# Reordering a fused sparse attention, MoE and token mixing kernel: the second group's scores, the token copies, theta and one transpose

**Profile.** How to read it: one execution, slowest core, us unless ns; L and a number is a source line. 1 busy time by engine, 2 the same in 40 slices (tenths; PEclk the granted TensorE clock), 3 DMA queues, 4 the chain that set the end, 5 groups by cost and what they waited for, 6 DMA issues and landing times.

```text
span 519.7 us, 9072 instructions
## 1 busy us (share of the span) xinstructions
PE 506.5 (97%) x3428; PEld 412.3 (79%) x3428; DVE 254.8 (49%) x611; ACT 202.6 (39%) x394; POOL 221.2 (43%) x186
## 2 busy tenths in 40 slices
PE   7998999999999999999999999999999999999997
PEld 6777877777778788878777888788888888788886
DVE  3788734436352444545456666573436541832223
ACT  1778554455445235352535455453322120500000
POOL 3115552832345748584848587664504111000000
PEclk9899999999999999999999999999999999999999
DMA  9977979442223454353456999997647755776661
GB/s 175 180 170 157 214 141 232 77 130 82 80 84 128 130 148 140 104 141 102 141 135 144 284 277 297 250 295 272 256 106 227 195 173 158 226 251 202 191 209 45
DMA packets 189059, 90.30 MB, mean 174 GB/s; under 512 B 148120, under 2 KB 172952, under 8 KB 187288
## 3 DMA queue, kind: packets, MB, share of 16 engines
q1 hardware_dynamic: 174754, 75.28, 56.9%
q10 hardware_dynamic: 13462, 11.82, 7.4%
q0 software_dynamic: 800, 2.62, 1.3%
HBM read 70.12 MB, written 19.14 MB: 172 GB/s over the span
## 4 chain that ended last, share of the span: by engine, by line
PE 80%; DVE 7%; DMA 6%; issue 2%; SPq 2%; ACTq 1%; ACT 1%; POOL 1%; POOLq 0%; DVEq 0%
PE bank L915 69%; PE bank L989 3%; PE bank L1025 3%; DMA ln_sq<-ln_split 2%; PE bank L1004 2%; DMA tokT<-tok_split 1%; DMA qk_nat<-in_q 1%; ACTq L852 1%; DVE x L1481 1%; PE bank L952 1%; DVE turn_r L1436 1%; PE bank L921 1%; SPq L381 1%; DVE hs L1501 1%; DMA w_raw<-in_moe_w_ch 1%
## 5 line engine op out<-in xcount | busy, mean ns | idle before, releaser
L915 PE MATMUL bank<-w2s,hs 128*128 128x512 f32 x576 | 144.2, 396 | 1.7 <-DVE hs L1501 1.7
L915 PE MATMUL bank<-xT,w1s 128*128 128x512 f32 (+1 forms) x588 | 139.4, 383 | 0.0
L915 PEld LDWEIGHTS bank<-w2s,hs 128*128 128x128 f32 x576 | 105.8, 188 | 25.6 <-DVE hs L1501 3.6
L915 PEld LDWEIGHTS bank<-xT,w1s 128*128 128x128 f32 x588 | 106.6, 188 | 20.9 <-DVE xT L1415 0.2
L613 POOL TENSOR_TENSOR w1s<-w_raw,w1s 128x512 fp32r<-128x512 f32 x47 | 62.7, 1334 | 113.2 <-ACT w2s L745 113.1
L915 PE MATMUL bank<-zs,tokT 128*128 128x512 f32 x432 | 100.7, 390 | 0.2 <-DMA tokT<-tok_split 0.2
L915 PEld LDWEIGHTS bank<-zs,tokT 128*128 128x128 f32 x432 | 80.8, 188 | 18.1 <-DMA tokT<-tok_split 1.0
L615 POOL TENSOR_TENSOR w2s<-w_raw,w2s 128x512 fp32r<-128x512 f32 x48 | 68.9, 1436 | 0.0
L1501 DVE SCALAR_TENSOR_TENSOR hs<-bank,hs 128x512 fp32r<-128x512 f32 x48 | 33.0, 688 | 72.2 <-ACT hs L798 72.2
L798 ACT ACTIVATE hs<-bank 128x512 fp32r<-128x512 f32 x48 | 28.6, 595 | 60.0 <-PE bank L915 60.0
L669 POOL DMA_DIRECT2D out<-y_out x10 | 5.8, 578 | 96.8 <-DVE y_out L1552 96.8
(11 more groups left out here) (118 smaller groups left out, 538.1 us busy)
## 6 DMA issues: line engine op xcount, KB each, us to landing
w_raw<-in_moe_w_ch SPq DMA_DIRECT2D x96, 256.0 KB, 3.3
tokT<-tok_split SPq DMA_DIRECT2D x12, 1536.0 KB, 7.2
tok_split<-tokT ACTq DMA_DIRECT2D x12, 768.0 KB, 5.1
u_split<-u SPq DMA_DIRECT2D x11, 256.0 KB, 2.2
u_sq<-u_split SPq DMA_DIRECT2D x44, 64.0 KB, 2.4
vwin<-in_v SPq DMA_DIRECT2D x15, 176.0 KB
x_split<-x SPq DMA_DIRECT2D x10, 256.0 KB, 3.4
x_sq<-x_split SPq DMA_DIRECT2D x40, 64.0 KB, 3.8
```

The lines of the kernel that those rows point to most:

```text
L915: mm = pe.matmul(dst, lhs(a), rhs(b), start=first and i == 0, stop=last and i == 2)
```

**Timings so far.**

- time, median of 3 runs: 524.5 us (517.35 to 524.74)
- profiled execution: its time, its span: 521.49 us, 519.7 us
- TensorE (PE) busy: 506.5 us, 97% of the span
- VectorE (DVE) busy: 254.8 us, 49%
- ScalarE (ACT) busy: 202.6 us, 39%
- GpSimd (POOL) busy: 221.2 us, 43%
- granted TensorE clock: 0.997 of full speed over the span, 0.79 in 12 to 20 us

**Reference program.**

```python
# attention: q, k, v of 2 x 8 heads x 768 x 64; window 16, blocks of 32
scores_l = scale * q @ k.T, kept where |i - j| < 16
scores_s = scale * q @ k_sum.T + log(32)      # k_sum: max of k over each block
a = softmax(concat(scores_l, scores_s)); x = a @ concat(v, v_sum)   # v_sum: mean of v
# MLP: x of 2 x 768 x 512, w_ch1 512 x 2048, w_ch2 2048 x 512
x = x + relu(layernorm(x) * g @ w_ch1) @ w_ch2
# mixing: w_theta 512 x 512, w_tok_r and w_tok_i 768 x 768, w_ch 512 x 512
theta = x @ w_theta
y = w_tok_r @ (x * cos(theta)) + w_tok_i @ (x * sin(theta))
u = x + y; out = u + relu(u @ w_ch)
```

**Patch.** Five parts. The scores of group 1 are issued in lead step 3 right behind those of group 0, with their row minima, and ScalarE takes the exponents of groups 0 and 1 ahead of the copy of q in their steps. The second layer's tile 0 is transposed on TensorE at step 17 where it went by a trip through DRAM; tiles 4 and 8 were on TensorE already. In the token steps ScalarE copies the high part of a token tile ahead of the weights' high parts and the trigonometric functions, and VectorE transposes the token tile ahead of the hidden layer's low part. The load of theta's weights moves from step 12 to 14, its high part from the end of step 14 to 15, its low part from step 15 to 16.

```diff
--- before.py
+++ after.py
@@ -275,7 +275,7 @@
 
     def by_trip(t):
 
-        return t < TT and t not in (CT, 2 * CT)
+        return t < TT and t % CT != 0
 
     def trips_before(t):
 
@@ -452,7 +452,7 @@
             def trip_x2(s):
 
                 c, q = s // FT, s % FT // BODY
-                if c == 1 and s % BODY == 1:
+                if c == 1 and s % BODY == 1 and q >= 1:
                     store_x2(q)
                     reload_x2(q)
                 if c == 2 and s % BODY == 3 and q < CT - 1:
@@ -466,7 +466,7 @@
                 if s == 5:
                     place_means(6)
                     place_means(7)
-                if s == 12:
+                if s == 14:
                     sp.wait_ge(pv_done, N_GROUPS)
                     sp.dma_start(th_raw[:, :, :], theta_v).then_inc(theta_in, 16)
 
@@ -656,7 +656,7 @@
                     block_means(3, 1, steps)
                 if r == 0 and i > CT and i - CT - 1 < ST:
                     z_low(i - CT - 1)
-                if s == FT - 1:
+                if s == FT:
 
                     pool.wait_ge(th_hi, 1)
                     pool.tensor_tensor(th[:, 1], th_raw[:, :, :], th[:, 0].bitcast(F32), ALU.subtract).then_inc(th_lo, 1)
@@ -720,11 +720,13 @@
             def lead(m):
                 if LAG_P <= m < LEAD + LAG_P:
                     keep_p(m - LAG_P)
+                if m in (LAG_S, LAG_S + 1):
+                    exponent(m - LAG_S)
                 if m < LEAD:
                     keep_q(m)
                 if m == LEAD + LAG_S - 1:
                     w_high(0, 0)
-                if LAG_S <= m < LEAD + LAG_S:
+                if LAG_S + 2 <= m < LEAD + LAG_S:
                     exponent(m - LAG_S)
                 if m == LEAD + LAG_V - 3:
 
@@ -819,7 +821,7 @@
                     exponent(beside(s))
                 if s >= 2:
                     w_high(s + 2, (s + 2) % 4)
-                if s == FT - 2:
+                if s == FT - 1:
                     act.wait_ge(theta_in, 16)
                     act.activation(th[:, 0], th_raw[:, :, :], ACT.Copy).then_inc(th_hi, 1)
 
@@ -864,14 +866,14 @@
                     reload_ln(i + CT)
                 if tok_step(s - 1) is not None:
                     save_tok(*tok_step(s - 1))
+                if tok_step(s) is not None:
+                    tok_high(*tok_step(s))
                 if s + 2 < STEPS:
                     w_high(s + 2, (s + 2) % 4)
                 if r == 0 and i > CT and i - CT - 1 < ST:
                     z_high(i - CT - 1)
                 if r == 3:
                     trig(i - CT)
-                if tok_step(s) is not None:
-                    tok_high(*tok_step(s))
 
             def uT_high(m):
                 act.wait_ge(u_turned, m + 1)
@@ -1041,7 +1043,10 @@
 
                     pe.wait_ge(sums_kept, done_before(SUMS_AT, m))
                     pe.wait_ge(mean_kept, done_before(GATHER_AT, m))
-                    scores(m - LAG_S)
+                    if m != LAG_S + 1:
+                        scores(m - LAG_S)
+                    if m == LAG_S:
+                        scores(1)
                 if m < LEAD:
                     turn_qk(m)
                 if m in SUMS_AT:
@@ -1175,8 +1180,8 @@
                 c, i, r = s // FT, s // BODY, s % BODY
                 hidden(s, 0)
                 hidden(s, 1)
-                if s == 2 * FT + 1:
-                    x2_turn(CT)
+                if r == 1 and not by_trip(i - CT):
+                    x2_turn(i - CT)
                 project(s - 1, 0)
                 project(s - 1, 1)
                 if r == 2:
@@ -1439,8 +1444,10 @@
                 dve.tensor_scalar(turn_r[:, :], turn_r[:, :], PI_F32, -PI_F32, ALU.min, ALU.max).then_inc(turn_d, 1)
 
             def lead(m):
-                if LAG_S <= m < LEAD + LAG_S:
+                if LAG_S <= m < LEAD + LAG_S and m != LAG_S + 1:
                     lowest_of(m - LAG_S)
+                if m == LAG_S:
+                    lowest_of(1)
                 if m < LEAD:
                     keep_k(m)
                 if m in SUMS_AT:
@@ -1536,9 +1543,10 @@
                     xT_low(i + CT, i - CT * c, c + 1)
                 if r == 3:
                     reduce_angle(i - CT)
+                if tok_step(s) is not None:
+                    tok_turn(*tok_step(s))
                 hidden_low(s)
                 if tok_step(s) is not None:
-                    tok_turn(*tok_step(s))
                     tok_low(*tok_step(s))
                 if r == 0 and c == 1:
                     ln_moments(i + CT)
```

**Forecast.** TensorE, busy for 97% of the span, was taken to bound the kernel. The terms 0.9 + 0 + 1.2 - 0.4 gave 1.7 us off, 0.3%; the forecast was 522.5 us, between 516.5 and 526, with 0.96 for within 2%.

**After the run.** The kernel now needs 0.55% more time.

The changed kernel took 520.98 us, the median of 22 runs (518.45 to 525.32). The kernel before, over as many runs, took 518.17 us (515.71 to 524.74), not the 524.5 us of its first three. The ratio is 1.0055, 95% interval 1.0035 to 1.0075: slower by about 2.9 us.

The account below looks back on a forecast made before the run.

Parts of the forecast that it names:

- has steps to spare: Theta's weights, loaded and split in later steps: the later load has steps to spare, so it costs 0.
- The second group's scores in an idle wait: Lead: group 1's scores (1.20 us) move into TensorE's 1.68 us idle time; worth up to 1.2 us, counted 0.9 us.
- Tile 0 on TensorE: Step 17: four transposes, 0.66 us, stand just ahead of TensorE's 0.70 us wait; costs and gains nearly nothing, counted 0.
- the wait that they were to remove: Step 42: theta's product waited 1.18 us; with the token copy ahead of the weights that wait goes, 1.2 us off.
- The other side: Steps of remainder 3: token copy waits for VectorE, holding up weights' high parts and rotation; new waits, 0.4 us in all.
- the prediction's main way to a slower time: Weights' high parts held behind token copies make TensorE wait about 1.5 us in each of three tile rounds, giving 527 us.

**Why the prediction was wrong.**

**The main cause: theta's low part was moved under VectorE's norm operation.** The forecast was a gain of 1.7 us; measured was a loss of 0.55% (0.35 to 0.75%), about 2.9 us. The prediction had put theta's later load, high part and low part at nothing, since theta's load "has steps to spare". This is the step that failed. There was time to spare for their consumer, and TensorE never waited for theta's weights; there was none for what runs beside them. In step 16, where the second chunk of the MLP begins, GpSimd's 4.6 us operation overlaps VectorE's first norm operation of that chunk (the centred and scaled row times `g`), which then takes 2.46 us in place of 0.75 us. Its result goes through DRAM and back to VectorE ahead of the hidden layer's low part, for which TensorE waits. With this one line moved, alone, the kernel took 1.008 (1.0048 to 1.0111) of the time before, 520.48 against 516.97 us. With the load and the high part moved too it was 1.002 (0.9994 to 1.0045) on another chip, and why that is less is open. With all three of theta's edits out of the changed kernel the ratio fell to 1.0031 (1.0013 to 1.005); on another chip, with the token order out already, taking them out as well brought it from 1.0055 to 1.001, 520.61 to 518.07 us.

The second chunk shows it in every profile. It took 101.12 to 101.16 us in the four profiles with all three theta edits, and 98.94 to 99.82 us in five without any; the low part alone gave 100.00 us, with a wait in two of the four rounds. The sixth profile without the edits, the kernel before's own, an execution 3.3 us over its median, had 100.54 us. The difference is that TensorE waits once in each of the chunk's four tile rounds (a round is the four steps given to one tile), 0.24 us each in the changed kernel, with 0.53 to 0.58 us lost each time by the starts of its products. That is 2.1 us of the loss (101.13 against 99.07 us). The waits view of 175 to 275 us has for the changed kernel, run again:

```profile
PE bank L917 <- DVE hs L1508: 1.2, 5, 0.3
```

and for the kernel without theta's edits and the token order, in the same stretch:

```profile
PE bank L917 <- DVE hs L1508: 0.3, 1, 0.3
```

The numbers are the sum in us, the count and the longest. The one wait that both have is at the chunk's start.

In every round the wait goes with one more overlap. Shortly before the hidden layer's low part VectorE makes the angle operation (`turn_r`, which subtracts the second part of the multiple of 2 pi from theta), and GpSimd splits the weights at about that time. In all eleven profiles together the second chunk has 44 rounds. In 22 of them the angle operation began after GpSimd's and took 0.95 to 1.74 us, and these are the 22 in which TensorE waited; in the other 22 it began first or with it and took 0.69 us. In the second round the margin of those that began first was 0.03 to 0.51 us, so the kernel before sits close to this edge, and in its own profile three of the four rounds fell over it without theta's edits.

One late round also makes the next late. In the changed kernel, run again, against the one without theta's edits and the token order, ScalarE's trigonometric functions, its next hidden copy and VectorE's next norm operation all come 1.6 us later after the sums, the norm's data come back 0.96 us later (40.44 and 39.48 us after them), and the angle operation meets GpSimd's split again. This chain is read from the traces; no run with another order of the angle operation tested it.

**Overlap as a mechanism.** The VectorE operations that were stretched have two inputs in SBUF (`x` and `g_row`; `turn_k` and `turn_r`), and both ended 0.54 to 0.55 us after GpSimd's operation did (181.59 against 181.04 us, 195.80 against 195.26 us), a little less than one of them takes alone (0.75 and 0.69 us). The hidden low part (one input in a bank) and the norm's statistics (one input), in the same 4.6 us, kept their 0.68 and 0.69 us. The Trainium skill, SBUF — State Buffer, section "Who interferes with whom", says that a VectorE instruction with two SBUF inputs contends with a GpSimd one that reads SBUF, since its second input comes through a shared read port, and that whichever issues second is blocked until the first is finished. It also says there that a VectorE instruction with at most one SBUF input, outside its two-port modes, does not contend. The traces agree, with these numbers.

**The second group's scores in an idle wait: right in kind, and smaller.** The wait for q fell from 1.68 to 0.64 us, but 0.87 us of a new wait, for v, stood behind it (1.12 and 2.09 us in the profile with this part alone, where the clock also fell): work moved ahead of one load met the next. In profiles with TensorE's clock at full speed through the lead, the first hidden product started at 53.43, 53.51 and 53.84 us without this part and at 53.23, 52.92, 52.93 and 52.81 us with it: 0.6 us earlier, where 0.9 us were counted. Alone it gave a ratio of 0.9991 (0.9963 to 1.0019), which does not tell 0.6 us from nothing. The step as such held; its term was 0.3 us too large.

**Tile 0 on TensorE: free, as predicted.** The transposes fit into the wait that stood there; the product behind them starts 3.37 us after the sums began, 3.38 us before. With the lead's part and this one alone the ratio was 1.001 (0.9979 to 1.0041).

**The token copies: the wait that they were to remove does not go with their order.** The prediction took 1.2 us off for a wait of theta's product in step 42, seen in one execution. That wait is set by when a weights' load lands, in both orders: with the old one the weights' copy began 55.0, 56.4 or 57.7 us after the chunk's first sums and the wait was 0, 0.97 or 2.24 us, with the new one it began at 58.1, 58.7 or 59.9 us and the wait was 0, 0.31 or 1.44 us. In the old order ScalarE copies the weights, then the token tile, and the copy of theta's input (`x2T`) began 4.0 us after the weights' copy. In the new order the token copy goes first, and `x2T` still stands behind the weights' copy, 1.06 us after it. But in three of four profiles with the new order the weights' load landed 6.3 to 6.8 us after its issue, where it took 4.05 to 4.2 us in all seven with the old one, and that took back most of the gain. Why it lands later is open. TensorE's wait was absent in three profiles with the old order (the lead's part alone, theta's edits alone, the low part alone) and 0.97 to 2.24 us in four; with the new order it was 0, 0.31, 0.39 and 1.44 us.

The other side, 0.4 us for weights held back behind token copies, and the prediction's main way to a slower time, 1.5 us of it in each of three rounds, were not seen in any profile. The one wait for weights, 1.71 us with the token order and no theta edits, came behind a load that landed 6.1 us after its issue, 2.8 us after the token copy had ended. Whether the order makes such loads later was not isolated.

What the order costs in all is not settled. The third chunk, the only stretch in which it changes anything, took 97.13 to 98.39 us in the four profiles with it and 96.21 to 98.75 us in the seven without. Alone it gave 1.0036 (1.0004 to 1.0068), more than theta's edits alone on the same chip, with intervals that overlap; 7 of its 12 executions had a reduced clock in the lead, and at full clock the order alone is 0.6 us and theta's edits alone 1.3 us slower than the kernel before (but tile 0 alone 1.4 us too, so 1 us is not resolved there). Out of the changed kernel, on one chip, it gave back 0.85 us of 4.0 us, within the intervals. It is likely the smaller part of the loss.

**The starting point.** The forecast of 522.5 us set out from a median of three runs, 524.5 us; less 1.7 us that is 522.8 us, and the last 0.3 us has no term. Over 22 runs the kernel before takes 518.17 us. So that the forecast time came within 1.5 us of the measured 520.98 us was luck, by two errors that cancel: some 6 us too slow a start, and a gain of 1.7 us for a loss of 2.9 us.

**What to carry to other kernels.**

When work is moved to a "free" step, look up what the neighbours run there, not only when its consumer needs it: a long GpSimd operation stretches VectorE operations with two SBUF inputs that start inside it, and what counts is what waits for those. A wait seen once behind a load is a draw of that execution; before pricing its removal, follow the queue and see whether what TensorE waits for still stands behind that load in the new order. Work moved ahead of one load is worth no more than the time until the next load is wanted.

**What the runs showed of the hardware that was not expected.**

- TensorE's granted clock fell to half, the 1.2 GHz level, for a stretch of the lead in four of the eleven profiles, of four different kernels, within 12 to 24 us, after the engine had waited for q, or for q and v. In the kernel before's profile it was 0.50 in 14 to 16 us, the mean of 12 to 20 us was 0.79 and the first hidden product started at 54.79 us; with the token order alone it was 0.60 and 56.74 us; at full clock it was 53.43 to 53.84 us without the lead's edit. So by an estimate from these starts an execution loses 1.2 to 3.1 us here by chance, as much as the whole change does.
- A VectorE operation that grew by 1.7 us could cost more than that. With theta's edits the changed kernel lost 2.5 us (520.61 against 518.07 us), and with the low part alone in step 16 the kernel took 520.48 us against 516.97 us before (6 and 17 runs): the later chain met a second overlap, the angle operation inside the split of weights (0.69 to 1.46 us), and a rhythm in which TensorE waits in each round. With theta's edits alone it was less, 1.002 (0.9994 to 1.0045).
- A wait of TensorE that the profile shows as 0.24 us cost 0.53 to 0.58 us by the starts of its products.
